# A fused attention, feed-forward and gated-convolution kernel: output transposes in 64-row halves, and one tail convolution by TensorE

## What was changed

Two parts. First, the output of a pair is transposed in ten pieces of 64 rows by 128 tokens in place of four of 128 by 128 and one of 128 by 64; head 0 goes into one PSUM bank and head 1 into another, `o_t` is padded to 640 columns, all ten transposes stand after `scores(0, 4)`, and VectorE scales each head's 128x320 in one instruction. VectorE's copies `TAILS 2` and `HIGH 2` change places, and both stores of a pair wait for both heads. Second, in the last chunk convolution 3 leaves GpSimd: GpSimd writes five diagonal 128x128 matrices of its taps ahead of time, and TensorE adds five 32-bit products of them with the shifted rows in PSUM; the blocks are kept in the order 0, 1, 2, 3, and VectorE's and ScalarE's steps of the ending are put in a new order.

```diff
 PE_ORDER
-    ("turn", ALL, 2), ("last tokens", 0, 0), ("scores", 0, 4), ("last tokens", 1, 0), ("scores", 1, 4),
+    ("turn", ALL, 2), ("scores", 0, 4), ("last tokens", ALL, 0), ("scores", 1, 4),
 DVE_ORDER
-    ("turn", TAILS, 1), ("scores", 0, 3), ("scores", 1, 3), ("turn", HIGH, 2), ("turn", TAILS, 2),
+    ("turn", TAILS, 1), ("scores", 0, 3), ("scores", 1, 3), ("turn", TAILS, 2), ("turn", HIGH, 2),
     ("last tokens", 0, 0), ("scores", 0, 4), ("last tokens", 1, 0), ("scores", 1, 4), ("turn", TAILS, 3),
...
-KEPT = (3, 0, 1, 2)
-BY_POOL = 3
-ENDING = [("tail part", k) for k in range(KT)] + [("tail keep", k) for k in KEPT] + [("tail value", k) for k in range(KT)]
-ENDING += [("tail conv", BY_POOL), ("tail conv", 0), ("tail sigmoid", 0), ("tail conv", 1), ("tail sigmoid", 1)]
-for k in (0, 1):
-    ENDING += [("tail gated", k), ("tail gated part", k)]
-ENDING += [("tail conv", 2), ("tail sigmoid", BY_POOL), ("tail sigmoid", 2), ("tail gated", BY_POOL), ("tail gated part", BY_POOL),
-         ("tail gated", 2), ("tail gated part", 2)]
+BY_PE = 3
+ENDING = [("tail taps", 0)] + [("tail part", k) for k in range(KT)] + [("tail keep", k) for k in range(KT)]
+ENDING += [("tail value", k) for k in range(KT)] + [("tail conv", BY_PE), ("tail conv", 0), ("tail sigmoid", 0), ("tail conv", 1),
+                                                     ("tail sigmoid", 1), ("tail gated", 0), ("tail gated", 1),
+                                                     ("tail gated part", 0), ("tail gated part", 1), ("tail conv", 2),
+                                                     ("tail sigmoid", BY_PE), ("tail sigmoid", 2), ("tail gated", BY_PE),
+                                                     ("tail gated", 2), ("tail gated part", BY_PE), ("tail gated part", 2)]
...
-            o_t = tile("o_t", [P, S])
+            o_t = tile("o_t", [P, NQ * P])
...
-        tail_tokens = ps_turn[TAILS][0:TAIL, P:2 * P]
+        turned_tokens = [ps_out[:, 0:NQ * D], ps_turn[TAILS][:, P:P + NQ * D]]
...
 GpSimd: conv_last is removed
+            def diagonal_taps(c, _):
                 pool.wait_ge(x_turned, LAST_TURN)
+                pool.wait_ge(conv_loaded, 16)
                 for w in range(CONV):
+                    pool.tensor_tensor(taps[:, w, :], id_sb, conv_sb[:, BY_PE, w:w + 1].broadcast_to([P, P]),
+                                       ALU.mult).then_inc(taps_ready, 1)
...
 TensorE
-            def tokens(pair, n):
+            def tokens(pair):
                 pe.wait_ge(attn_copied, 2 * pair + 2)
-                if n == 1:
-                    pe.wait_ge(tails_ready, NQ * (pair + 1) + (TOKENS_AFTER if pair + 1 < PAIRS else 0))
-                if n == 0:
-                    for t in range(FULL):
-                        last_one = pe.transpose(ps_out[:, t * P:(t + 1) * P], o_t[:, t * P:(t + 1) * P], id_sb[:, :])
-                else:
-                    last_one = pe.transpose(tail_tokens, o_t[:, FULL * P:S], id_sb[:, :])
-                last_one.then_inc(tokens_turned, 1)
...
+                pe.wait_ge(tails_ready, NQ * (pair + 1) + (TOKENS_AFTER if pair + 1 < PAIRS else 0))
+                for t in range(NQ):
+                    for h in range(2):
+                        rows = slice(h * D, (h + 1) * D)
+                        last_one = pe.transpose(turned_tokens[h][:, t * D:(t + 1) * D], o_t[rows, t * P:(t + 1) * P], id_sb[rows, rows])
+                        if t == NQ - 1:
+                            last_one.then_inc(tokens_turned, 1)
...
+            def conv_last(c, k):
+                if k != BY_PE:
+                    return
+                pe.wait_ge(taps_ready, CONV)
+                pe.wait_ge(tail_kept, k + 1)
+                pe.wait_ge(halo_ready, c + 1)
+                for w in range(CONV):
+                    last_one = pe.matmul(pe_conv, taps[:, w, :], x_t[:, k, w:w + LAST], start=(w == 0), stop=(w == CONV - 1))
+                last_one.then_inc(tail_pe_conv, 1)
...
 VectorE, tokens(pair, n): one instruction for each head in place of one for the full tiles and one for the tail
+                dve.tensor_tensor(tokens_of[par][:, :, n * D:(n + 1) * D], turned_tokens[n].rearrange("p (t d) -> p t d", d=D),
+                                  inv[:, :, n:n + 1].broadcast_to([P, NQ, D]), ALU.mult).then_inc(tokens_ready, 1)
```

More of the change, by code:

```diff
@@ L376, in program @@
         tail_conv = sem("tail_conv")
-        tail_pool_conv = sem("tail_pool_conv")
+        taps_ready = sem("taps_ready")
+        tail_pe_conv = sem("tail_pe_conv")
         tail_sigmoid = sem("tail_sigmoid")
@@ L439, in program @@
         tail_bank = ps_ring + ps_h
+        taps = x_tok[:, :, :].rearrange("p a n -> p (a n)")[:, 0:CONV * P].rearrange("p (w n) -> p w n", w=CONV)
+        pe_conv = tail_bank[BY_PE][:, LAST:2 * LAST]
         def token_tile(c, t):
@@ L511, in store @@
                 par = pair % 2
-                sp.wait_ge(tokens_ready, 2 * pair + 1)
+                sp.wait_ge(tokens_ready, 2 * pair + 2)
                 sp.dma_start(x_dram[pair * S:pair * S + FULL * P, :].rearrange("(t p) n -> p t n", p=P),
                              tokens_of[par][:, 0:FULL, :]).then_inc(stored[par], 16)
-                sp.wait_ge(tokens_ready, 2 * pair + 2)
                 sp.dma_start(x_dram[pair * S + FULL * P:(pair + 1) * S, :],
@@ L687, in halo_last @@
             def halo_last(c, k):
-                if k == KEPT[0]:
+                if k == 0:
                     pool.wait_ge(conv_step, conv_done(c))
                     pool.tensor_copy(x_t[:, :, 0:HALO], x_t[:, :, CH:]).then_inc(halo_ready, 1)
[L693 to L698, removed]
+            def diagonal_taps(c, _):
                 pool.wait_ge(x_turned, LAST_TURN)
-                out_ = gate[:, k, 0:LAST]
-                term = x_tok[:, 0, 0:LAST]
+                pool.wait_ge(conv_loaded, 16)
                 for w in range(CONV):
[L703 to L706, removed]
-                    else:
[L708 to L713, removed]
+                    pool.tensor_tensor(taps[:, w, :], id_sb, conv_sb[:, BY_PE, w:w + 1].broadcast_to([P, P]),
+                                       ALU.mult).then_inc(taps_ready, 1)
+            run({"stats": inverse_deviation, "keep": halo, "tail keep": halo_last, "tail taps": diagonal_taps})
         @block.tensor
@@ L809, in values @@
                     last_one.then_inc(out_ready, 1)
-            def tokens(pair, n):
+            def tokens(pair):
                 pe.wait_ge(attn_copied, 2 * pair + 2)
-                if n == 1:
-                    pe.wait_ge(tails_ready, NQ * (pair + 1) + (TOKENS_AFTER if pair + 1 < PAIRS else 0))
-                if n == 0:
-                    for t in range(FULL):
-                        last_one = pe.transpose(ps_out[:, t * P:(t + 1) * P], o_t[:, t * P:(t + 1) * P], id_sb[:, :])
-                else:
-                    last_one = pe.transpose(tail_tokens, o_t[:, FULL * P:S], id_sb[:, :])
-                last_one.then_inc(tokens_turned, 1)
+                if pair == 0:
+                    pe.wait_ge(cleared_tails, 5)
+                pe.wait_ge(tails_ready, NQ * (pair + 1) + (TOKENS_AFTER if pair + 1 < PAIRS else 0))
[5 more added lines that the diff above has]
+                            last_one.then_inc(tokens_turned, 1)
             def turn_rows(c, t):
@@ L871, in _ @@
                     elif kind == "last tokens":
-                        tokens(pair - 1, x)
+                        tokens(pair - 1)
                     elif kind == "next turn":
@@ L966, in _ @@
             run({"turn": turn_rows, "residual": residual, "up": up, "down": down, "value": value, "project": project,
-                 "tail value": value_last, "tail project": project_last})
+                 "tail value": value_last, "tail conv": conv_last, "tail project": project_last})
         @block.scalar
@@ L1095, in sigmoid_last @@
             def sigmoid_last(c, k):
[L1096 to L1099, removed]
+                if k == BY_PE:
+                    act.wait_ge(tail_pe_conv, 1)
+                    act.wait_ge(out_stored, 16 * KT * c)
+                    act.activation(gate[:, k, 0:LAST], pe_conv, ACT.Sigmoid).then_inc(tail_sigmoid, 1)
+                    return
+                act.wait_ge(tail_conv, CONV * (k + 1))
                 act.activation(gate[:, k, 0:LAST], gate[:, k, 0:LAST], ACT.Sigmoid).then_inc(tail_sigmoid, 1)
@@ L1123, in _ @@
                     dve.memset(v_tail[n][h][rows, :], 0.0).then_inc(cleared_tails, 1)
+            dve.memset(o_t[:, S:], 0.0).then_inc(cleared_tails, 1)
             dve.memset(sums[:, :, :, :], 1.0).then_inc(cleared_sums, 1)
@@ L1281, in conv_last @@
             def conv_last(c, k):
-                if k == BY_POOL:
+                if k == BY_PE:
                     return
@@ L1285, in conv_last @@
                     dve.wait_ge(out_stored, 16 * KT * c)
-                dve.wait_ge(tail_kept, KEPT.index(k) + 1)
```

(1 more changed line is left out.)

## The computation

```python
q, k = rotate(q), rotate(k)
attn = softmax(q @ k.T / sqrt(64))              # per batch and head
x = (attn @ v).transpose(0, 2, 1, 3).reshape(4, 576, 512)
xn = (x - mean(x)) / sqrt(var(x) + 1e-6) * g_ln
x = x + relu(xn @ w_ch1) @ w_ch2                # 512 -> 2048 -> 512
xp = pad(x, 4 zero tokens ahead)
gate = sigmoid(sum(conv_w[w] * xp[:, w:w + 576] for w in range(5)))
out = (gate * (x @ w_val)) @ w_out
```

## Where the time went without the edit

| quantity | value |
|---|---|
| time, median of 3 runs | 791.98 us (791.92 to 794.11) |
| the profiled execution: time, and span of the trace | 791.08 us, 789.3 us |
| mean granted TensorE clock | 0.994 |
| PE, DVE, ACT, POOL busy over the span | 770.3, 404.2, 310.7, 216.1 us |
| attention, 36 to 262 us: PE, DVE, ACT, POOL busy | 222.1, 176.2, 170.9, 172.3 of 226 us |
| ending, 764 to 789.3 us: PE, DVE, ACT, POOL busy | 17.6, 15.3, 6.8, 6.4 of 25.3 us |

### Its profile

How to read it: one execution, slowest core, us unless ns; L and a number is a source line. 1 busy time by engine, 2 the same in 40 slices (tenths; PEclk the granted TensorE clock), 3 DMA queues, 4 the chain that set the end, 5 groups by cost and what they waited for, 6 DMA issues and landing times.

```text
span 789.3 us, 13746 instructions
## 1 busy us (share of the span) xinstructions
PE 770.3 (98%) x5500; PEld 601.5 (76%) x5500; DVE 404.2 (51%) x751; ACT 310.7 (39%) x676; POOL 216.1 (27%) x130
## 2 busy tenths in 40 slices
PE   7999999999999999999999999999999999999996
PEld 4566666666666678888888888888888888889995
DVE  4777777777788554444613036622046440157216
ACT  3777777777777442322212122112141111131222
POOL 4999889889940000000001000010000010000002
PEclk9999999999999999999999999999999999999998
DMA  8686766776862643273011520020600020400800
GB/s 222 138 227 162 206 168 165 193 186 158 214 156 68 193 162 100 89 249 71 1 44 77 180 74 2 1 107 27 214 27 1 0 108 34 153 1 1 339 35 28
DMA packets 70735, 90.33 MB, mean 114 GB/s; under 512 B 24080, under 2 KB 52624, under 8 KB 67856
## 3 DMA queue, kind: packets, MB, share of 16 engines
q1 hardware_dynamic: 70240, 88.86, 39.3%
q10 hardware_dynamic: 432, 0.59, 0.2%
HBM read 62.53 MB, written 13.63 MB: 96 GB/s over the span
## 4 chain that ended last, share of the span: by engine, by line
PE 91%; DMA 3%; DVE 3%; ACT 1%; issue 1%; SPq 0%; ACTq 0%; DVEq 0%
PE ps_out L806 11%; PE ps_y L879 8%; PE ps_y L880 8%; PE ps_y L881 8%; PE ps_h L879 8%; PE ps_h L880 8%; PE ps_h L881 8%; PE ps_scores L748 7%; PE ps_turn L775 4%; PE ps_ring L879 4%; PE ps_ring L880 4%; PE ps_ring L881 4%; PE ps_scores L750 2%; PE ps_turn L780 1%; DMA wx_lo<-wo_lo_scratch 1%
## 5 line engine op out<-in xcount | busy, mean ns | idle before, releaser
L1236 DVE SCALAR_TENSOR_TENSOR h_lo<-ps_h,h_hi 128x512 fp32r<-128x512 f32 (+1 forms) x80 | 51.0, 637 | 288.4 <-ACT h_hi L1057 288.4
L1057 ACT ACTIVATE h_hi<-ps_h 128x512 fp32r<-128x512 f32 (+1 forms) x80 | 44.5, 556 | 298.8 <-PE ps_h L881 298.7
L1147 DVE TENSOR_REDUCE neg_max<-ps_scores 128x1 f32<-128x576 f32 (+1 forms) x160 | 119.9, 751 | 44.0 <-PE ps_scores L750 34.9
L990 ACT ACTIVATE probs<-ps_scores,neg_max 128x576 f32<-128x576 f32 (+1 forms) x160 | 118.7, 742 | 55.8 <-DVE neg_max L1147 53.8
L879 PE MATMUL ps_y<-h_hi,w_hi 128*128 128x512 f32 (+1 forms) x320 | 119.0, 372 | 1.1 <-DVE h_lo L1236 1.1
L879 PE MATMUL ps_h<-normed_hi,w_hi 128*128 128x512 f32 (+1 forms) x320 | 119.7, 374 | 0.0
L880 PE MATMUL ps_h<-normed_lo,w_hi 128*128 128x512 f32 (+1 forms) x320 | 119.2, 373 | 0.0
L881 PE MATMUL ps_h<-normed_hi,w_lo 128*128 128x512 f32 (+1 forms) x320 | 119.2, 373 | 0.0
L881 PE MATMUL ps_y<-h_hi,w_lo 128*128 128x512 f32 (+1 forms) x320 | 118.3, 370 | 0.0
L880 PE MATMUL ps_y<-h_lo,w_hi 128*128 128x512 f32 (+1 forms) x320 | 118.3, 370 | 0.0
L670 POOL TENSOR_TENSOR rstd<-moments,eps 128x1 f32<-128x1 f32 x18 | 4.3, 240 | 403.1 <-DVE moments L1188 401.9
(11 more groups left out here) (143 smaller groups left out, 1339.8 us busy)
## 6 DMA issues: line engine op xcount, KB each, us to landing
moved<-parts SPq DMA_DIRECT2D x28, 432.0 KB, 5.6
raw<-in_qk SPq DMA_DIRECT2D x15, 576.0 KB, 6.6
swapped<-in_qk SPq DMA_DIRECT2D x60, 144.0 KB, 5.2
spare<-in_w_ch SPq DMA_DIRECT2D x16, 512.0 KB, 4.3
v_main<-in_v SPq DMA_DIRECT2D x32, 128.0 KB, 2.4
x_scratch<-tokens SPq DMA_DIRECT2D x16, 256.0 KB, 2.5
wx_hi<-wo_hi_scratch SPq DMA_DIRECT2D x4, 1024.0 KB, 4.7
wx_lo<-wo_lo_scratch SPq DMA_DIRECT2D x4, 1024.0 KB, 8.2
```

The costliest lines, as they stand in the source:

```text
L990: act.activation(p[0:rows, h, :].rearrange("p (c n) -> p c n", c=2), ps_scores[h][0:rows, :, 0:NC], ACT.Exp, bias=neg_max[0:rows, par, t, ...
L1057: act.activation(h_hi[:, f % 2, 0:CHS[c]], ps_h[f % 2][:, 0:CHS[c]], ACT.Relu).then_inc(h_hi_ready, 1)
L1147: dve.tensor_reduce(neg_max[0:rows, pair % 2, t, h:h + 1], ps_scores[h][0:rows, :, 0:NC], AX.XY, ALU.max, negate=True).then_inc(max_ready, 1)
L1236: dve.scalar_tensor_tensor(out=h_lo[:, f % 2, 0:CHS[c]], in0=ps_h[f % 2][:, 0:CHS[c]], scalar=0.0, in1=h_hi[:, f % 2, 0:CHS[c]].bitcast(F3 ...
```

## Timing with the edit

The edit saved 0.72% of the run time.

| quantity | before | changed |
|---|---|---|
| time, median of 6 runs | 793.93 us (791.92 to 794.35) | 786.18 us (785.58 to 790.48) |
| ratio, with 95% interval | | 0.9928 (0.9909 to 0.9947) |
| the profiled execution: time, span | 791.08, 789.3 us | 790.48, 788.7 us |
| ending: from the start of the first value product to that of the last projection product | 18.41 us | 14.26 us |
| one pair of the attention, in its steady part | 14.97 us | 14.84 us |

By the ratio the kernel is 5.7 us faster, with 4.2 and 7.2 us as the ends of the interval.

A forecast was written before the change was run, and what follows sets the result against it. It took TensorE to bound the attention, and VectorE, then TensorE from the projection's start, the ending. 791.98 - 3.5 (ending) - 3.2 (attention) = 785.3 us, range 781.5 to 789.5.

The forecast's parts named there:

- two terms: Forecast savings of 3.5 us in the ending and 3.2 us in the attention, both subtracted from 791.98 us.
- slow rate: Ending: projection matmuls every 0.21 us, as after the pause before; the ending then gains only 1.5 us.
- The mechanism: Ending: with GpSimd quiet, convolutions 0 and 1 each lose 1.0 us on four later taps, 3.04 to 2.04 us.
- block 0 being kept earlier: Ending: with the faster convolutions, it lets the projection start near 775.3 instead of 778.20 us.
- the gating and splitting of the last two blocks: Ending: with convolution 2 and its sigmoid, moved forward 2.5 to 3 us, so these blocks can start near 779.5 us.
- the fast rate: Ending: projection matmuls every 0.12 to 0.13 us; 24 from 779.5 end at 782.4 against 786.3 us, given as 3.5 us.
- the five tap products: Ending: TensorE's five products fill part of the pause before the projection, so the fast rate was expected.
- Its first step: Attention: ten half transposes take about 0.4 us, cutting TensorE's work about 0.5 us a pair, perhaps 0.2 us counting.
- the multiplication by 16: Attention: 0.2 us saved a pair, times 16 pairs, makes 3.2 us.
- The slower outcome: Attention: longer second scaling holds next pair's transposes, 0.35 us a pair adds 5.6 us; ending returns 1.5; 796 us; slower 0.06.

## Afterwards

### Why the prediction was right, and where its parts were not

The main cause of the gain is the ending of the last chunk. With the ending changed alone the kernel ran at 0.9948 of the time before (0.9930 to 0.9967), and the distance from the first value product to the last projection product fell from 18.41 to 14.23 us. With the attention's transposes changed alone the ratio was 0.9999 (0.9979 to 1.0019). The forecast of 785.3 us was met (786.18 us), but by a sum whose two terms were off in opposite directions; that it came so close is in part luck. The forecast gain was 6.7 us, from a time before of 791.98 us; the ratio gives 5.7 us.

The ending was forecast at 3.5 us and gave 4.15 us. Part of the difference is a slip: the forecast's own times of the end, 786.3 and 782.4 us, are 3.9 us apart, and its slow rate (24 products, 0.21 us each, from 779.5 us) gives 1.8 and not 1.5 us. The mechanism was right: VectorE's convolutions 0 and 1 ran beside GpSimd's convolution 3 and were slowed by it. The four later taps took 3.30 and 3.04 us before and 2.05 and 2.05 after, and when nine useless GpSimd instructions were put back into the changed kernel they took 3.10 and 2.92 us and the ending grew by 2.61 us. The Trainium skill, "SBUF — State Buffer", section "Who interferes with whom", says that a VectorE instruction with two SBUF inputs contends with a GpSimd instruction that reads SBUF; these traces agree in the time, with 0.73 to 0.83 us a tap (it reads the rows and the running sum) beside GpSimd and 0.51 without it.

What the forecast sized too small is the order of the steps, which it named only as block 0 being kept earlier. It expected the gating and splitting of the last two blocks 2.5 to 3 us earlier; counted from the first value product, the first of these two splits started 3.94 us earlier (14.87 and 10.93 us). With the old order put back into the changed kernel the ending took 15.44 instead of 14.26 us. Two things make that up: VectorE's first tap started 0.86 us later, 0.77 of it a wait for block 3 to be kept ahead of block 0, and the other 0.3 us goes with gating, rounding and splitting one block after another, which left VectorE idle 0.47 us before each split. So the order was worth 1.18 us, and convolution 3 leaving GpSimd 2.97 us with the old order (18.41 to 15.44, TensorE's kept clock included) and 2.61 us with the new one.

The forecast hung 2 us of the ending on TensorE's clock (3.5 us at the fast rate, 1.5 us at the slow one) and credited the five tap products with keeping it. The second does not hold: with the tap products left out of the changed kernel, TensorE paused 1.51 us, kept its clock at 1.00 and ended in 14.24 us. The first was tested in the kernel before alone. There the first half of the projection did run at a granted clock of 0.50, which is 1.2 GHz, after a pause of 4.65 us. But when that pause was filled with useless products, the kernel before gained only 0.16 us: at the slow clock TensorE came to the last two blocks just 0.35 us after VectorE's split of the first of them had ended, and at the full clock it waited 1.67 us for it. What the slow clock would cost the changed kernel was not tried. An estimate from the traces is 1.4 us: the first 24 products took 5.02 us before, nearly all of it at the slow clock (778.20 to 783.22), and the same from 778.92 us would end at 783.94, where the last two blocks now start at 782.52. So the forecast's price for the slow clock, 2 us, was of about the right size by this estimate; what it had wrong is what kept the clock.

The attention was forecast at 3.2 us, and of that 0.70 us is seen in the trace; the time, with an interval from 1.7 us faster to 1.5 us slower, does not hold 3.2 us and cannot tell 0.70 us from nothing. This is the term that failed. Its first step held: the ten 64-row transposes run two at a time and start within 0.30 us, where the five of before held TensorE for 0.59 and 0.27 us, and only a part of the saving counts, because the second of the last two scores waits for an exponential. It started 0.28 us after that exponential's end before, and 0.05 us after it now. A steady pair fell by 0.13 us (14.97 to 14.84), not by 0.2. The main step that was wrong is the multiplication by 16: it took every pair for a steady one. The two last full pairs carry VectorE's normalisation of the first rows and are longer (15.32 us before), and the transposes, now behind scores that wait for an exponential, come later there: VectorE's scaling, which had followed directly on its copies, starts 0.35 us later, and TensorE's next product with v waits 0.35 us for it. The last pair's store also waits for both heads, 0.20 us more, and the next weights wait behind it. With 0.18 us in the pair before, 0.73 of 1.43 us went back. In addition, in two of the five traces with the new transposes TensorE waited once for a copy of the rotated keys, which took 8.62 and 8.34 us to land, and lost 0.7 and 0.5 us; the three traces with the old transposes show no such wait. That the shorter pair leaves these copies less slack is likely, but not shown.

The slower outcome, in which the second scaling, 0.47 instead of 0.27 us, holds the next pair's transposes, did not come in the steady pairs: that scaling ended at 164.19 us in the pair looked at, and TensorE, busy with its products with v, came to the next transposes only at 164.45. Its nearest kin is the wait of 0.35 us for the first scaling in the last two full pairs.

The two parts add up to 4.15 + 0.70 = 4.9 us, inside the 4.2 to 7.2 us of the ratio; whether the rest up to 5.7 us is scatter was not settled.

### What to carry to other kernels

Ahead of a fixed sequence in which nothing overlaps, look for a helper engine that is slowing the engine it helps: compare the same instruction in a stretch with the helper and in one without (3.04 against 2.04 us here), and hand the helper's share to an engine that is waiting. Before a slow clock is priced, ask when the engine's next input is ready: in the kernel before, a rate of one half over 4.4 us was worth 0.16 us, because VectorE was nearly as late as the slow TensorE, and the same clock in the changed kernel would by the estimate above have cost 1.4 us. And a saving per iteration must be checked in the first and last iterations, where other work shares the engines: here half of it was lost in the last two full pairs and the last store.

### What the runs showed of the hardware

- TensorE's granted clock fell to 0.50 after a pause of 4.65 us and stayed at 1.00 through pauses of 1.51, 1.58, 1.67 and 1.73 us in four of the experiments.
- The five 32-bit products of 128x256 with a diagonal 128x128 matrix appear as ten instructions, which start 0.21 to 0.22 us apart, so that a product takes 0.43 us, against 0.12 us for one pass of the projection's products of the same size.
- VectorE's first tap, with one SBUF tensor and a scalar for each partition, was also slower beside GpSimd: 0.53 to 0.82 us against 0.35.
